# Four transposes of an expert tile's loop move from behind the first layer's matmuls to in front of them

### What is the reference?

```python
x = attention_output                      # 2304 tokens x 512
e_idx = argmax(x @ w_gate, axis=1)        # one expert of 8 for each token
for e in range(8):
    mask = e_idx == e
    h = np.maximum(x[mask] @ w1[e], 0.0)  # 512 -> 1024
    ye = h @ w2[e]                        # 1024 -> 512
    out[mask] = gate_w[mask, None] * eom[mask, e, None] * ye
y = g(out @ w_in) @ w_out                 # g(h) = h * sigmoid(h); 512 -> 2048 -> 512
```

### What does the change do?

The call of `tile_transpose(t + 2, ...)` moves from behind `tile_up` to in front of the wait for `xt_lo` and of `tile_up`, directly behind `hidden_transpose(t)`. The other engines' programs are as they were.

```diff
                 if down:
                     hidden_transpose(t)
+                if load:
+                    tile_transpose(t + 2, i + 1, par)
                 if up:
                     pe.wait_ge(xt_lo_done, t + 2)
                     tile_up(t + 1, e, None if down else lambda: tile_transpose(1, 0, 1))
-                if load:
-                    tile_transpose(t + 2, i + 1, par)
                 if beside:
                     beside()
                 if down:
```

### What did one profiled run look like?

The page is one execution under the profiler, slowest core; times in us unless marked ns, Lnnn a source line. Parts: engine busy times, 40 slices in busy tenths (PEclk is TensorE's granted clock), DMA queues, the critical chain, the costliest instruction groups (busy, mean ns, idle before and its releaser), DMA issues.

```text
span 883.5 us, 20242 instructions
## 1 busy us (share of the span) xinstructions
PE 866.3 (98%) x7394; PEld 784.7 (89%) x7395; DVE 559.8 (63%) x837; ACT 433.4 (49%) x793; POOL 297.7 (34%) x264
## 2 busy tenths in 40 slices
PE   7999999979999999999999999999999999999997
PEld 5888888878888888888888899999999999999997
DVE  4777777798704799930470145642668998778882
ACT  5666666543433444334434557655666743333430
POOL 5687776624434555544452210000000011111111
PEclk9999999989999999999999999999999999999999
DMA  5555555316713578561111047745467644444421
GB/s 163 149 163 155 157 163 155 116 47 215 244 49 113 179 254 261 166 173 48 65 48 36 13 116 183 191 121 141 115 195 206 191 150 138 134 130 121 141 73 48
DMA packets 126679, 122.04 MB, mean 138 GB/s; under 512 B 35040, under 2 KB 101728, under 8 KB 126624
## 3 DMA queue, kind: packets, MB, share of 16 engines
q1 hardware_dynamic: 119088, 103.15, 40.0%
q0 software_dynamic: 3504, 11.28, 3.9%
q10 hardware_dynamic: 4032, 6.86, 2.1%
HBM read 86.39 MB, written 34.88 MB: 137 GB/s over the span
## 4 chain that ended last, share of the span: by engine, by line
PE 94%; DVE 2%; SPq 1%; POOL 1%; DMA 1%; issue 0%; ACT 0%; POOLq 0%; DVEq 0%
PE bank L731 24%; PE bank L729 24%; PE bank L730 24%; PE bank L806 4%; PE bank L745 4%; PE bank L759 3%; PE bank L964 3%; PE bank L724 2%; PE bank L786 1%; PE bank L934 1%; PE bank L1003 1%; PE bank L779 1%; PE bank L908 1%; PE bank L768 1%; PE bank L762 1%
## 5 line engine op out<-in xcount | busy, mean ns | idle before, releaser
L712 POOL DMA_INDIRECT out<-temps,ids x18 | 25.1, 1395 | 323.8 <-DVE temps L1653 321.3
L684 POOL TENSOR_TENSOR h_lo<-h_raw,h_hi 128x512 fp32r<-128x512 f32 x49 | 76.7, 1585 | 126.4 <-ACT h_hi L1221 126.4
L729 PE MATMUL bank<-ops,place 128*128 128x384 f32 (+1 forms) x357 | 119.1, 334 | 0.0
L731 PE MATMUL bank<-ops,place 128*128 128x384 f32 (+1 forms) x357 | 118.3, 331 | 0.0
L730 PE MATMUL bank<-ops,place 128*128 128x384 f32 (+1 forms) x357 | 118.3, 331 | 0.0
L1715 DVE TENSOR_TENSOR temps<-temps,bank 128x384 f32<-128x384 f32 x72 | 39.7, 553 | 73.9 <-PE bank L731 73.8
L729 PE MATMUL bank<-place,ops 128*128 128x256 f32 x294 | 83.2, 283 | 0.0
L730 PE MATMUL bank<-place,ops 128*128 128x256 f32 x294 | 83.2, 283 | 0.0
L731 PE MATMUL bank<-place,ops 128*128 128x256 f32 x294 | 83.2, 283 | 0.0
L1624 DVE CAST w_hi<-ahead 128x1024 fp32r<-128x1024 f32 x48 | 52.3, 1091 | 45.2 <-PE bank L731 45.0
L729 PE MATMUL bank<-w_hi,h_hi 128*128 x200 | 80.4, 402 | 0.2 <-issue 0.2
(11 more groups left out here) (251 smaller groups left out, 2160.1 us busy)
## 6 DMA issues: line engine op xcount, KB each, us to landing
ahead<-in_moe_w SPq DMA_DIRECT2D x56, 512.0 KB, 4.6
h_rows<-temps SPq DMA_DIRECT2D x96, 192.0 KB, 2.5
w_raw<-h_rows SPq DMA_DIRECT2D x17, 512.0 KB, 3.8
y_sorted<-y ACTq DMA_DIRECT2D x25, 256.5 KB, 3.0
raw<-h_rows SPq DMA_DIRECT2D x10, 512.0 KB, 3.7
tail<-h_rows SPq DMA_DIRECT2D x9, 512.0 KB, 3.7
qk<-in_k SPq DMA_DIRECT2D x16, 256.0 KB, 4.5
vs<-in_v SPq DMA_DIRECT2D x16, 256.0 KB, 2.9
```

Of the source, the lines that this page charges most:

```text
L684: nc.gpsimd.tensor_tensor(h_lo[:, fs, :], h_raw[:, fs, :], h_hi[:, fs, :].bitcast(F32), ALU.subtract).then_inc(h_lo_done, 1)
L729: mm(o, left_hi, right_hi, start=first, stop=False, skip_group_check=shared)
L731: return mm(o, left_lo, right_hi, start=False, stop=last, skip_group_check=shared)
```

### How long did it take before?

| | before |
|---|---|
| median of 3 runs | 885.59 us (883.13 to 885.63) |
| the profiled execution's span | 883.5 us |
| TensorE matmuls busy (PE) | 866.3 us, 98% of the span |
| VectorE, ScalarE, GpSimd busy | 63%, 49%, 34% |
| PE's share of the chain that ended last | 94% |
| matmul `bank<-w_hi,xt_hi`, mean | 402 ns |
| transposes of the rows (L934) | 100, 272 ns each (median) |
| landing of a gather `xt<-x_tok,idx`, whole kernel | 3.3 / 3.8 / 6.6 us (min / median / max) |

### What happened to the run time?

The edit hardly moved the run time (+0.3%).

| | before | after |
|---|---|---|
| median | 885.57 us (10 runs, 883.13 to 887.38) | 888.33 us (10 runs, 886.15 to 891.5) |
| ratio after / before | | 1.003, 95% interval 1.0017 to 1.0043 |
| the profiled execution's span | 883.5 us | 886.0 us |
| TensorE matmuls busy (PE) | 866.3 us | 866.2 us |
| PE's share of the chain that ended last | 94% | 91% |

The change made the kernel slower by 0.3%: 2.76 us by the medians, 2.5 us between the two profiled executions. TensorE's busy time is the same, so the difference is time in which it stands still. From 195 to 500 us the view of waits before listed no wait of TensorE; after it lists one (engine, line and tile, what was waited for: us in total, times, longest).

A forecast was written before the change was run, and what follows sets the result against it. TensorE was taken as the bound, without gaps; joining blocks and earlier copies gain nothing, and one wait in the first full tile goes through to the end: about 885.6 + 2.9 = 888.5 us, 886.2 to 890.0 in 8 cases of 10.

The forecast's parts named there:

- the term of 2.9 us: TensorE's one wait for tile 2's gather in the first full tile: 2.5 to 3.1 us plus a little for the signal.
- The possibility that the landing counts from the end of the issue: Tile 2's gather: if landing counts from the end of its issue, TensorE's wait is almost 1 us more.
- The prediction's chances: Whole kernel: faster by over 0.3% 0.05, within 0.3% 0.43, slower by over 0.3% 0.52.
- The prediction's way to a smaller loss: Rows land within 3.7 us, stall 2.4 us, blocks of twelve return 0.03 us in each of 23 tiles: 887.3 us.
- the shortest stall: TensorE's wait for tile 2's rows if they land within 3.7 us: 2.4 us.

### Why was the prediction right?

**The main cause.** TensorE waits once, for the rows of tile 2. With the change their transposes are due directly behind the transposes of tile 0's hidden rows, while the gather that fetches them starts at 210.02 us and takes 3.8 us. The trace shows one wait of 2.36 us there, the only one that the change added in the experts. With the new order in tile 0 alone the kernel took 888.47 us, all of the loss; with the new order in every other tile 885.08 us; with the new order everywhere and the gather issued 8 us earlier 885.84 us; before the change it took 885.5 us in the same comparison.

**The size of the wait.** The prediction took the gather's start before the change, 209.87 us, added a landing of 3.7 to 4.3 us, and set against it 211.10 us, the place where the transposes would be due: 2.5 to 3.1 us, 2.9 with the signal. Measured the same way, from when the transposes were due to when they began, the delay is 213.85 - (211.10 + 0.14) = 2.61 us, inside that range; the 0.14 us is by how much the profiled execution after was later already when tile 0's hidden rows were transposed. (The 2.36 us of the view of waits are a shorter measure of the same wait, as they begin at the modelled end of the transposes ahead.) Its cost can be read without either: from the first hidden transposes of tile 0 to those of tile 23 the new order takes 286.61 us with the wait and 284.03 us with the gather issued earlier, 2.58 us less. So the term of 2.9 us was 0.3 us too large, since the sum took the middle of the landing times and the gather of tile 2 was at the short end of them: its transposes began 3.83 us behind its start. The possibility that the landing counts from the end of the issue, one more microsecond, is out by the same figure.

**Nothing later gives it back.** The prediction let the wait go through to the end, because TensorE waits for nothing behind it in the experts. The traces agree: the stretch from tile 0 to tile 23 grew by 2.40 us, the span by 2.5 us, and from the end of that stretch to the end of the kernel it is 389.3 us before and 389.2 us after. The median grew by 2.76 us. The forecast was 888.5 us, the median is 888.33 us; as the loop lost 2.40 us and not 2.9, part of that closeness is scatter between runs, a matter of luck. The prediction's chances parted at a change of 0.3%, and the measured ratio of 1.003, with an interval of 1.0017 to 1.0043, lies on that border, so the runs don't say on which side it is; that the kernel became slower is clear.

**Joining the blocks saves nearly nothing.** The prediction compared a block of eight transposes, 0.80 us to the next start, with one of four, 0.36 us, took 0.11 us for each transpose, and saw no price of a block to be saved. The tiles show that: 12.343 us a tile before and 12.335 us after. That is 0.17 us over 22 tiles, and the two kernels with the new order (in every tile with an early gather, or in every tile but tile 0) and without the wait take 0.18 us less than the kernel before from tile 0 to tile 23 (284.03 against 284.21). The reading left out one thing that cancels: the joined block takes 1.23 us (448.62 - 447.39), more than 0.80 + 0.36 = 1.16, and in return one slower step is gone, since the first matmul behind such a block stands 0.31 us ahead of the next one and not 0.23 (448.62 and 448.93 us in the trace after). The prediction's way to a smaller loss, 887.3 us, counted on a gain of 0.03 us a tile; this is about four times too much, and at this size it can't be told from scatter in the total time. (It also put the shortest stall at 2.4 us, where its own figures give 209.87 + 3.7 - 211.10 = 2.47.)

**The copies gained nothing from earlier transposes.** The prediction said that ScalarE must move the first layer's output before it copies the rows out of PSUM. The trace of ScalarE has it so in both orders: before, the rows of tile 2 are transposed from 216.70 us and their first copy starts at 217.40; after, they are transposed from 213.85 us and the copy starts at 220.54, in both kernels directly behind the two moves of the first layer's output (from 216.22 and from 219.37 us). The earlier rows lay in PSUM until then.

**A rule of the Trainium skill.** The Trainium skill, page "DMA: Bandwidth & Descriptors", section "Rules for kernel authors", says to issue a DMA early and to wait on it late, so that its fixed cost runs beside the compute. The case agrees in both directions: the change moved the wait 5.6 us towards the issue and lost 2.76 us, and moving the issue 8.0 us ahead as well won it back.

### What carries over to other kernels?

Before an instruction moves ahead in a loop, look at the first turn, where the pipeline is still filling: a buffer that is a whole tile early in the steady state may come too late at the start, and a wait there that nothing absorbs goes through to the end. Then look at what the late producer itself waits for; here a gather stood behind a subtraction that it doesn't need, and exchanging two lines removed the wait. And joining two blocks of the same kind saves only what starting a block costs, which the distance of the starts around a short and a long block, with the first step behind each, tells before anything is built.

### What did the runs show of the hardware that was not expected?

A longer wait cost more than itself. After waits of 2.36 us (the change) and 2.24 us (the new order in tile 0 alone) TensorE's granted clock stayed at 1.00 of full speed, here in the table by stretches of the kernel after the change (window and its length; busy us and instructions of TensorE's matmuls, its weight loads, VectorE, ScalarE and GpSimd; the granted clock; the DMA share and GB/s):

```profile
210.00:214.00 4.00, 1.61 (x10) 1.00 (x10) 3.83 (x10) 2.75 (x6) 3.23 (x3) 1.00 0.70 184
214.00:218.00 4.00, 4.00 (x20) 3.36 (x20) 4.00 (x2) 0.00 (x0) 3.12 (x2) 1.00 0.81 286
```

After a wait of 4.08 us, with the gather issued one place later, the granted clock was still 1.00 when work began again at 218.17 us, then 0.50 from 219 to 222 us, with the matmuls 0.43 us apart instead of 0.23, and 1.00 again from 222.5 us: the lower of the clock's two levels, 1.2 GHz instead of 2.4. That added 1.6 us to a wait that had grown by 1.72 us. One profiled execution shows each of the three cases. The Trainium skill, page "TensorE: Matmul & The Clock Gate", section "What's actually happening", says that the array's clock is held at half speed by default and released by activity; the steps of 0.43 and 0.23 us agree.

The gather was slower than a plain estimate. The Trainium skill, page "DMA: Bandwidth & Descriptors", section "Anatomy of one DMA", gives a transfer issued from GpSimd 2.0 us plus its bytes over 436 GB/s, which for the 256 KB of a tile would be an estimated 2.6 us. In the traces gathers took 3.6 to 4.7 us from issue to landing around tile 0, beside the loads of the weights (after the change the DMA share was 0.82 from 205 to 210 us and 0.70 from 210 to 214 us); here the measured time holds, and that the other loads are the reason is not shown.
